# Gate and value of a gated MLP by Strassen's scheme, with weight sums prepared during attention, and an ELU of two operations

### What is the reference?

```python
def _attn_ref(q, k, v):                      # q, k, v: (8, 8, 576, 64), chunks of 64
    scores = scale * np.matmul(q_c, k_c.transpose(0, 1, 2, 4, 3))
    scores = scores - np.max(scores, axis=-1, keepdims=True)
    attn = np.exp(scores)
    attn = attn / (np.sum(attn, axis=-1, keepdims=True) + 1e-09)
    return np.matmul(attn, v_c)
# its output is laid out as x: (4608, 512)
def _moe_ref(x, w_in, w_out):                # w_in (512, 2048), w_out (2048, 512)
    h = x @ w_in
    g = np.where(h > 0.0, h, np.exp(np.minimum(h, 0.0)) - 1.0)
    return g @ w_out
def _moe2_ref(x, w_gate, w_val, w_out):      # w_gate, w_val (512, 1536), w_out (1536, 512)
    gate = 1.0 / (1.0 + np.exp(-(x @ w_gate)))
    return gate * (x @ w_val) @ w_out
```

### What was edited?

Stage two works in 6 spans of 768 tokens and 6 pairs of weight blocks. The products x by w_gate and x by w_val of a pair, two by two quarters each, are made by 7 products of sums of quarters instead of 8 (Strassen's scheme in Winograd's form), each of 6 matmuls with 384 moving columns; the 7 products go through two PSUM banks in turn, and some add onto what the bank holds. VectorE and ScalarE read each product and add. The result's 36 matmuls of a pair (512 columns) run in two runs of 18, one behind the 7 gate products of the next pair and one behind its value products. The sums of weight quarters and their two parts are made by GpSimd during stage one, one piece between two loads of q, k, v, and go to DRAM; a ring of three slots brings them back, one half pair at a time. The sums of x are made by GpSimd, once a span. In stage one the ELU is max(exp(min(h, 0)) - 1, h), one VectorE operation fewer.

```diff
+    FP = w_gv.shape[0]
+    SPAN_GROUPS = 6
+    SPAN = SPAN_GROUPS * P
+    SPANS = TILES * TOK // SPAN
+    HS = SPAN // 2
+    KH = KT // 2
+    NOPS = 7
...
+        x_op = at_room("x_op", [P, NOPS, 2, KH, HS], 0, F32R)
+        gates = at_room("gates", [P, 4, HS], 10752)
+        ring = at_room("ring", [P, RING, KH, 2, NOPS, P], 12288, F32R)
...
+        W_OP = (0, 4, 1, 5, 3, 2, 6)
+        BEGINS = (True, True, False, False, True, False, False)
+        ACT_READ = {0: 1, 2: 2, 7: 3}
+        DVE_READ = {1: 1, 3: 2, 4: 3, 5: 4, 6: 5, 8: 6, 9: 7, 10: 8, 11: 9, 12: 10, 13: 11}
+        OUTPUTS = ((0, 0), (1, 1), (1, 0), (0, 1))
...
+        def op_source(j):
+            def y_part(half_k, half_t):
+                return y_in[:, KH * half_k:KH * (half_k + 1), HS * half_t:HS * (half_t + 1)]
+            return (y_part(0, 0), t_sum[:, 1, :, :], y_part(1, 0), t_sum[:, 2, :, :], t_sum[:, 0, :, :], t_sum[:, 3, :, :],
+                    y_part(1, 1))[j]
...
+            def prepare(pair, k):
+                if k < 4:
+                    sp.dma_start(prep_raw[:, 0:4 * P], w_gv[pair, k // 2, k % 2, :, :]).then_inc(prep_loaded, 16)
+                else:
+                    sp.dma_start(prep_raw[:, :], w_out2[pair, :, :]).then_inc(prep_loaded, 16)
+                sp.wait_ge(prep_done, 5 * pair + k + 1)
...
+            def load_ring(half):
+                sp.dma_start(ring[:, half % RING, :, :, :, :].rearrange("p k w o c -> p (k w o c)").bitcast(F32),
+                             gv_scratch[half % (2 * FP), :, :]).then_inc(ring_loaded[half % RING], 16)
...
+            with sp.Fori(1, FP + 1) as tile:
+                for g in range(GROUPS):
+                    load_qkv(tile + 1, [g])
+                    if g > 0:
+                        prepare(tile - 1, g - 1)
                 store_y(tile - 1)
-                load_qkv(tile + 1, LATE)
+                prepare(tile - 1, 3)
+                prepare(tile - 1, 4)
...
+            for span in range(SPANS):
+                if span + 1 < SPANS:
+                    sp.wait_ge(op_lo_ready, NOPS * (span + 1))
+                    load_y(span + 1)
+                for h in range(2 * FP):
+                    half = 2 * FP * span + h
+                    if half + RING < HALVES:
+                        sp.wait_ge(product_done, NOPS * (half + 1))
+                        load_ring(half + RING)
+                    if h == 2 and span > 0:
+                        store_z(span - 1)
...
+            def sums(piece):
+                a21, a11, a12, a22, s1, s2, s3, s4 = (prep_raw[:, i * P:(i + 1) * P] for i in range(8))
+                nc.gpsimd.tensor_tensor(s1, a21, a22, ALU.add).then_inc(prep_summed, 1)
...
+                t1, t2, t3, t4 = (t_sum[:, i, :, :] for i in range(4))
+                pool.wait_ge(y_loaded, 16 * (span + 1))
+                nc.gpsimd.tensor_tensor(t1, b12, b11, ALU.subtract).then_inc(t_ready, 1)
+                nc.gpsimd.tensor_tensor(t3, b22, b12, ALU.subtract).then_inc(t_ready, 1)
+                pool.wait_ge(t_ready, 4 * span + 1)
+                nc.gpsimd.tensor_tensor(t2, b22, t1, ALU.subtract).then_inc(t_ready, 1)
+                pool.wait_ge(t_ready, 4 * span + 3)
+                nc.gpsimd.tensor_tensor(t4, b21, t2, ALU.subtract).then_inc(t_ready, 1)
+                for j in range(NOPS):
+                    pool.wait_ge(op_hi_ready, NOPS * span + j + 1)
+                    nc.gpsimd.tensor_tensor(x_op[:, j, 1, :, :], op_source(j), x_op[:, j, 0, :, :].bitcast(F32),
+                                            ALU.subtract).then_inc(op_lo_ready, 1)
...
+            def copy_first_product(n, m):
+                if m == 0:
+                    wait(act, dve_read, 11 * (n - 1) + DVE_READ[12])
+                act.wait_ge(product_done, 2 * NOPS * n + m + 1)
+                nc.scalar.activation(first_product[:, :], product(m), ACT.Copy).then_inc(act_read, 1)
...
+            def moe2_span(span, first=False, last=False):
+                for p in range(FP):
+                    n = FP * span + p
+                    new_ops = p == FP - 1 and not last
+                    copy_first_product(n, 0)
+                    if not (first and p == 0):
+                        round_a(n - 1, (p - 1) % FP, 2)
+                    act.wait_ge(product_done, 2 * NOPS * n + 3)
+                    nc.scalar.activation(gates[:, 0, :], product(2), ACT.Sigmoid).then_inc(act_read, 1)
+                    if not (first and p == 0):
+                        round_a(n - 1, (p - 1) % FP, 3)
+                    for i in range(1, 4):
+                        gate(n, i)
+                    if first and p == 0:
                         act.wait_ge(y_done, FB1 * TILES)
                         for kt in range(KT // 2):
                             nc.scalar.activation(stage[:, kt, :], bank[kt][:, :], ACT.Copy).then_inc(y_evac, 1)
+                    copy_first_product(n, 7)
+                    if new_ops:
+                        act.wait_ge(y_loaded, 16 * (span + 2))
+                        for j in range(NOPS):
+                            act.wait_ge(product_done, 2 * NOPS * n + NOPS + j + 1)
+                            round_op(span + 1, j)
+                    round_a(n, p, 0)
+                    round_a(n, p, 1)
+                    if p == 0 and not first:
+                        evacuate_z(span - 1)
...
                         dve.wait_ge(elu_exp, n + 1)
-                        nc.vector.tensor_scalar(half, half, -1.0, None, ALU.add).then_inc(elu_less1, 1)
-                        dve.wait_ge(elu_less1, n + 1)
-                        nc.vector.scalar_tensor_tensor(half, pre[:, :], 0.0, half, ALU.max, ALU.add).then_inc(g_ready, 1)
+                        nc.vector.scalar_tensor_tensor(half, half, -1.0, pre[:, :], ALU.add, ALU.max).then_inc(g_ready, 1)
...
+            def add_product(dst, other, n, m):
+                dve.wait_ge(product_done, 2 * NOPS * n + m + 1)
+                nc.vector.tensor_tensor(dst, other[:, :], product(m), ALU.add).then_inc(dve_read, 1)
...
+            def moe2_span(span, first=False):
+                for p in range(FP):
+                    n = FP * span + p
+                    evacuating = p == 1 and not first
+                    dve.wait_ge(act_read, 3 * n + ACT_READ[0])
+                    add_product(u2[:, :], first_product, n, 1)
+                    if evacuating:
+                        evacuate_z(span - 1, 3)
+                    add_product(u3[:, :], first_product, n, 3)
+                    if evacuating:
+                        evacuate_z(span - 1, 4)
+                    dve.wait_ge(dve_read, 11 * n + DVE_READ[3])
+                    add_product(gates[:, 1, :], u3, n, 4)
+                    if evacuating:
+                        evacuate_z(span - 1, 5)
+                    add_product(gates[:, 2, :], first_product, n, 5)
+                    add_product(gates[:, 3, :], u2, n, 6)
+                    if first and p == 0:
                         dve.wait_ge(y_done, FB1 * TILES)
                         for kt in range(KT // 2, KT):
                             nc.vector.tensor_copy(stage[:, kt, :], bank[kt][:, :]).then_inc(y_evac, 1)
+                    else:
+                        split_a(n - 1, (p - 1) % FP, 2)
+                        split_a(n - 1, (p - 1) % FP, 3)
+                    dve.wait_ge(act_read, 3 * n + ACT_READ[7])
+                    add_product(u2[:, :], first_product, n, 8)
+                    dve.wait_ge(product_done, 2 * NOPS * n + 10)
+                    nc.vector.tensor_tensor(value[:, 0, :], gates[:, 0, :], product(9), ALU.mult).then_inc(dve_read, 1)
+                    add_product(u3[:, :], first_product, n, 10)
+                    dve.wait_ge(dve_read, 11 * n + DVE_READ[10])
+                    add_product(value[:, 1, :], u3, n, 11)
+                    add_product(value[:, 2, :], first_product, n, 12)
+                    add_product(value[:, 3, :], u2, n, 13)
+                    multiply(n, 1)
+                    split_a(n, p, 0)
+                    multiply(n, 2)
+                    multiply(n, 3)
+                    split_a(n, p, 1)
...
+            def wait_for_bank(n, m, first):
+                if m < 2 and first:
+                    return
+                n, m = (n, m - 2) if m >= 2 else (n - 1, m + 12)
+                if m in ACT_READ:
+                    pe.wait_ge(act_read, 3 * n + ACT_READ[m])
                 else:
+                    pe.wait_ge(dve_read, 11 * n + DVE_READ[m])
+            def make_product(span, p, m, first):
+                n, w, j = FP * span + p, m // NOPS, m % NOPS
+                slot = (2 * p + w) % RING
+                dst = duo_banks[PRODUCT_DUO][:, m % 2, 0:HS]
+                wait_for_bank(n, m, first and p == 0)
+                if j == 0:
+                    pe.wait_ge(ring_loaded[slot], 16 * (2 * FP // RING * span + (2 * p + w) // RING + 1))
+                if p == 0 and w == 0:
```

(145 more changed lines are left out.)

287 lines of the change are left out of this document (120 added, 167 removed).

### Where does the old version spend its time?

One profiled execution on the slowest core, in us unless ns is written; L12 is line 12 of the kernel. 1 busy time (PEld: TensorE's weight loads), 2 busy tenths in 40 slices (PEclk: granted clock), 3 DMA queues, 4 the chain that ended last, 5 costly groups with the idle time before them and its releaser, 6 DMA issues.

```text
span 1757.0 us, 23457 instructions
## 1 busy us (share of the span) xinstructions
PE 1739.2 (99%) x9816; PEld 1432.3 (82%) x9816; DVE 703.5 (40%) x1116; ACT 462.1 (26%) x747; POOL 81.3 (5%) x34
## 2 busy tenths in 40 slices
PE   7999999999999999999999999999999999999999
PEld 5888888888888888888888888888888888888887
DVE  6765565656555556555622112121212212121211
ACT  4433333333232333233422112121211112121211
POOL 3410000000000000001430000000000000000000
PEclk9999999999999999999999999999999999999999
DMA  8001020202020101003320101010000101010000
GB/s 347 25 32 65 1 95 0 90 6 90 6 87 8 72 24 59 1 6 118 105 84 0 49 0 48 0 48 0 21 27 0 48 0 48 0 48 0 24 0 24
DMA packets 18750, 74.88 MB, mean 43 GB/s; under 512 B 2080, under 2 KB 2080, under 8 KB 15392
## 3 DMA queue, kind: packets, MB, share of 16 engines
q1 hardware_dynamic: 18144, 73.41, 11.6%
q10 hardware_dynamic: 576, 1.05, 0.2%
HBM read 55.57 MB, written 18.87 MB: 42 GB/s over the span
## 4 chain that ended last, share of the span: by engine, by line
PE 96%; DVE 2%; ACT 1%; DMA 0%; issue 0%; ACTq 0%
PE banks L585 93%; PE banks L566 1%; DVE act L474 1%; PE banks L546 1%; PE banks L553 1%; DVE act L476 0%; ACT act_hi L305 0%; ACT act L299 0%; DMA qk_in<-in_qk 0%; ACT weights L264 0%; DVE act_lo L478 0%; DVE act L466 0%; PE banks L607 0%; DVE probs L444 0%; DVE rowsum L437 0%
## 5 line engine op out<-in xcount | busy, mean ns | idle before, releaser
L585 PE MATMUL banks<-x_hi,weights 128*128 128x512 f32 x2864 | 886.7, 391 | 1.2 <-DVE act L476 1.2
L585 PEld LDWEIGHTS banks<-x_hi,weights 128*128 128x128 f32 x2864 | 534.4, 188 | 113.6 <-DVE act L476 1.4
L585 PE MATMUL banks<-x_lo,weights 128*128 128x512 f32 x1432 | 557.7, 389 | 0.0
L585 PE MATMUL banks<-act_hi,weights 128*128 128x512 f32 x1152 | 358.4, 392 | 0.5 <-DVE act_lo L478 0.5
L585 PEld LDWEIGHTS banks<-x_lo,weights 128*128 128x128 f32 x1432 | 268.8, 188 | 56.0
L585 PE MATMUL banks<-weights,act_hi 128*128 128x512 f32 x864 | 266.0, 389 | 0.0
L585 PEld LDWEIGHTS banks<-act_hi,weights 128*128 128x128 f32 x1152 | 213.9, 188 | 44.1 <-DVE act_lo L478 0.9
L500 DVE TENSOR_TENSOR act<-act,banks 128x512 f32<-128x512 f32 x108 | 74.2, 687 | 417.5 <-PE banks L585 413.6
L585 PE MATMUL banks<-act_lo,weights 128*128 128x512 f32 x576 | 224.6, 390 | 0.0
L585 PEld LDWEIGHTS banks<-weights,act_hi 128*128 128x128 f32 x864 | 162.2, 188 | 33.8
L359 ACT ACTIVATE act_hi<-act 128x512 fp32r<-128x512 f32 x108 | 68.3, 632 | 456.5 <-PE banks L585 395.9
(11 more groups left out here) (44 smaller groups left out, 572.1 us busy)
## 6 DMA issues: line engine op xcount, KB each, us to landing
qk_in<-in_qk SPq DMA_DIRECT2D x36, 512.0 KB, 5.8
y_scratch<-stage SPq DMA_DIRECT2D x9, 1024.0 KB, 5.0
stage<-y_scratch SPq DMA_DIRECT2D x9, 1024.0 KB, 6.5
raw<-in_w SPq DMA_DIRECT2D x12, 768.0 KB, 4.4
raw<-in_w SPq DMA_DIRECT2D x16, 512.0 KB, 12.2
v_rows<-in_v SPq DMA_DIRECT2D x32, 256.0 KB, 5.8
out<-v_rows SPq DMA_DIRECT2D x8, 1024.0 KB, 4.7
v_rows<-in_v ACTq DMA_DIRECT2D x4, 256.0 KB, 6.8
```

The lines of the kernel that those rows point to most:

```text
L585: last = nc.tensor.matmul(dst, stationary, moving, start=start and j == 0, stop=stop and j == 2)
```

### What were the times without the change?

| what | value |
|---|---|
| time, median of 3 runs | 1759.53 us (1759.47 to 1760.02) |
| the profiled execution | 1759.37 us, its span 1757.0 us |
| PE (TensorE matmul) busy | 1739.2 us, 99% of the span |
| PEld (weight load) busy | 1432.3 us, 82% |
| DVE (VectorE) busy | 703.5 us, 40% |
| ACT (ScalarE) busy | 462.1 us, 26% |
| POOL (GpSimd) busy | 81.3 us, 5% |
| ELU, subtraction of 1 (L474) | 144 operations, mean 593 ns, 85.4 us in all |
| low part of one 128x1024 weight block on POOL (L249) | mean 2412 ns |
| HBM traffic | 42 GB/s over the span; 379 GB/s in the first 40 us |
| chain that ended last | PE 96%, DVE 2%, ACT 1% |

### Faster or slower?

New time over old: 0.978, so faster.

| kernel | median us | lowest to highest | ratio to before, 95% interval |
|---|---|---|---|
| before | 1759.52 | 1759.47 to 1760.02 | |
| after | 1721.19 | 1718.44 to 1722.60 | 0.978 (0.9769 to 0.9792) |

The account below looks back on a forecast made before the run. TensorE alone was taken to bound stage two. From 1759.52 us, gate and value matmuls falling from 587 to 524 us saved 63 us, the ELU 1 to 2 us, and small stalls added 3 us: 1698 us, range 1691 to 1716 us.

Parts of the forecast that it names:

- the runs of result matmuls: Stage two: the runs of 18 result matmuls, 4.1 us each, were to absorb VectorE's splits and multiplications.
- GpSimd's seven low parts of x: Once per span in stage two: about 1.8 us each, begun a half pair early and ended before they are used.
- Spacing of 384-column matmuls: TensorE in stage two: 0.173 us per matmul, estimated halfway between 0.12 us for 256 columns and 0.2265 us for 512.
- Return of a bank: Stage two: a bank must be free one product (1.04 us) later; VectorE and ScalarE counted at 0.9 us, just fitting.
- The ELU: Lost operation is 85 us of VectorE work; TensorE waits for it only in the first blocks, gain 1 to 2 us.
- The ring of weights: Stage two weight loads: 1.8 MB needed in 11.4 us, about 160 GB/s, under the 379 seen.
- small stalls: 3 us added to the time, mostly where the banks of the result are emptied between products.
- The named way to slower: Bank's return misses its slot: 504 products wait 0.2 us each, costing 101 us, giving 1798 us; chance of slower 0.05.

### Why the prediction missed, and where the 21 us went

The forecast was 1698 us (1691 to 1716); the change took 1721.19 us. The direction and the mechanism of the gain were right, and one step failed. The runs without TensorE's long waits took 1700 us, so the other 2 us come from small terms, told below.

**The main cause.** The forecast said that the runs of result matmuls, 4.1 us long, absorb VectorE's splits and multiplications, and it reckoned GpSimd's seven low parts of x apart from that, only by whether they come in time. Each was right by itself. Both fall in the same microseconds, and there VectorE's operations with two inputs in SBUF take about 2.1 us instead of 0.55 us. VectorE then reads the next span's product 1 about 3 us late, and TensorE waits 2.8 us for the bank at each of the five borders between spans, 14.0 us in all; the matmuls behind these waits ran slower, another 7.2 us. With GpSimd's low parts cut to 16 columns the kernel took 1699.8 us; with all of GpSimd's work kept and only VectorE's product reads put ahead of some of those operations it took 1702.3 us, and with one split moved further 1700.4 us. So the collision, through TensorE's wait, costs 21 us.

**What it is.** With GpSimd filling unused memory for as long instead of subtracting, VectorE's operations were back at 0.56 us; reads of a product, one input in PSUM and one in SBUF, stayed at 0.55 us at all times. With the low parts cut in four short operations VectorE's took 0.9 us, as if each waits for the end of one GpSimd operation; that is read from the durations, no trace shows the wait itself. The Trainium skill gives the condition in "SBUF — State Buffer", section "Who interferes with whom": a VectorE instruction with two SBUF inputs contends with a GpSimd instruction that reads SBUF, and not with one that only writes it. The traces agree, 2.1 us against 0.55 us.

**The clock's part.** The stalls explain 14.0 of the 21 us. Behind them come the 24 product matmuls that finish the half pair, in the five borders (the chain in order of time: start, length, what):

```profile
1006.60 4.43 PE banks L830 x24
...
1146.81 4.48 PE banks L830 x24
...
1287.08 6.02 PE banks L830 x24
...
1428.88 7.28 PE banks L830 x24
...
1571.95 5.85 PE banks L830 x24
```

At the full rate of the same kernel, 42 in 7.30 us, 24 take 4.17 us. The five together are 7.2 us longer, 6.6 of it in the last three, in whose 20 us windows the granted clock reads 0.91, 0.83 and 0.91: TensorE was granted 1.2 GHz instead of 2.4 GHz for a part of them, after it had stood idle for 2.8 us. At the fourth border, in shorter windows, the clock reads 1.00 from 1424 to 1428 us, up to the end of the wait, and 0.50 from 1430 to 1434 us. 14.0 and 7.2 make 21.2 of the 21.4 us between 1721.2 and 1699.8. No forecast from the kernel before could read this off a row, since its clock was full throughout. The clock also goes with the spread of the changed kernel's runs: its mean was 0.998 in the run of 1718.44 us, 0.996 in two of 1721.1 and 1721.3 us and 0.995 in the one of 1722.60 us. In the version of 1700.4 us it was 1.0 in every run, and these still lie 1.8 us apart. The Trainium skill ("TensorE: Matmul & The Clock Gate", section "What's actually happening") describes an idle engine falling to the lower level and a busy one coming back; the trace agrees as far as it goes, and shows that not every stall of this length does it.

**The terms that held.**
- Spacing of 384-column matmuls: estimated 0.173 us, measured 7.30/42 = 0.174 us.
- Return of a bank: 1.04 us a product were to be enough. In pairs away from the borders TensorE never waits, and with all 14 products in one run it does not there either.
- GpSimd's low parts in time: the last ended at 1427.87 us, and without the stall it would have been needed at about 1429.0 us (1422.75 us and 36 matmuls of 0.174 us); 1.85 us each alone as estimated, up to 2.15 us in the collision.
- The preparation of the weights in stage one costs nothing: with it nearly left out the kernel took 1722.6 us. The ELU: with its third operation back the kernel took 1722.0 us, too little to tell from the spread of the runs, but stage two began at 867.89 us against 866.2 to 866.9 us in the profiles with two operations. That is 1.0 to 1.7 us, where 1 to 2 us were forecast.
- The ring of weights: no wait of TensorE for it in the changed kernel.

**What is left.** Without stalls the kernel takes 1700 us, where the sum without its 3 us for small stalls gave 1695. A pair takes 22.855 us (1200.96 to 1246.67 us for two) and not 84 x 0.1733 + 36 x 0.2265 = 22.71; the 18 result matmuls take 4.12 us where 18 x 0.2265 is 4.08. Over 36 pairs this is 5 us. It is largely a cost of changing between the two kinds of run: with all 36 result matmuls in one run, two changes a pair instead of four, a pair took 22.79 us (1031.23 to 1054.02 us), so two changes cost about 0.065 us and four about 0.13 of the 0.145 us. Against this stand the 3 us that the forecast counted for small stalls and that did not come as such.

The named way to slower, 0.2 us for each of 504 products, did not come: the waits for a bank are five, not 504, and each is 2.8 us long.

### What carries over to other kernels?

When work is given to an idle GpSimd, do not only ask whether it is ready in time: list what VectorE does in those microseconds, and count each operation with two SBUF inputs as lasting up to one GpSimd operation longer. While GpSimd reads SBUF, put such operations behind the reads that free a bank where you can, not in a row ahead of them; here a change of order on one engine was worth 21 us. Here a wait of 2.8 us of TensorE cost up to twice its length (2.8 and 3.1 us at the fourth border), because the clock fell at three of the five.

### What was not expected of the hardware?

- VectorE's subtraction and multiplication of 384 columns from SBUF went from 0.55 us to about 2.1 us beside GpSimd's subtraction of 768 columns, which itself went from 1.85 to about 2.15 us: it looks as if the two engines take turns by whole operations.
- Shorter turns are not free: four GpSimd operations of 192 columns took 2.27 us for the 1.85 us of one.
- Of five idle gaps of 2.8 us, two were followed by matmuls at nearly full rate (4.43 and 4.48 us for 24), three by slower ones (5.85 to 7.28 us). Gaps of 1.0 us, one at each border, in the run where GpSimd filled memory, left the mean granted clock at 1.0. But with the low parts in four operations two gaps of 0.8 and 0.9 us, 1.3 us of matmuls apart, were followed by a granted clock of 0.50 at two of the five borders.
